# Fused attention and mixture of experts on one core: where the softmax is normalised, how the query blocks are built, and where attention leaves its outputs

**Trace summary.** How to read it: one execution, slowest core, us unless ns; L and a number is a source line. 1 busy time by engine, 2 the same in 40 slices (tenths; PEclk the granted TensorE clock), 3 DMA queues, 4 the chain that set the end, 5 groups by cost and what they waited for, 6 DMA issues and landing times.

```text
span 1154.3 us, 19540 instructions
## 1 busy us (share of the span) xinstructions
PE 1111.9 (96%) x5976; PEld 978.5 (85%) x5977; DVE 576.0 (50%) x1234; ACT 318.2 (28%) x720; POOL 337.3 (29%) x304
## 2 busy tenths in 40 slices
PE   7997999999999999999999999999999999999992
PEld 6886989999999999999987888888888888888881
DVE  6988425345254353443446744444444445445445
ACT  6887213143242331431353011110202020200300
POOL 0022794222022022010197033150606060603223
PEclk9999999999999999999999999999999999999997
DMA  7997436113013012010266134241515151313428
GB/s 187 253 269 205 130 110 217 76 55 110 1 55 112 1 58 89 1 56 1 72 230 219 46 100 130 72 162 39 188 45 190 37 190 46 127 45 103 142 62 302
DMA packets 100056, 130.91 MB, mean 113 GB/s; under 512 B 25457, under 2 KB 57601, under 8 KB 100001
## 3 DMA queue, kind: packets, MB, share of 16 engines
q1 hardware_dynamic: 80576, 77.49, 21.5%
q10 hardware_dynamic: 13600, 33.76, 9.1%
q0 software_dynamic: 5824, 18.95, 5.0%
HBM read 86.66 MB, written 43.52 MB: 113 GB/s over the span
## 4 chain that ended last, share of the span: by engine, by line
PE 81%; DVE 5%; POOL 5%; DMA 4%; issue 3%; ACT 1%; ACTq 1%; SPq 0%; POOLq 0%; DVEq 0%
PE bank L698 23%; PE bank L870 19%; PE bank L845 19%; PE bank L730 11%; PE bank L883 3%; POOL mlp_weights L513 2%; DVE mx L1204 2%; PE bank L857 2%; POOL token_rows_a L608 1%; PE bank L776 1%; DVE x_sb L997 1%; PE bank L671 1%; PE bank L646 1%; POOL mlp_weights L510 1%; DMA token_rows_b<-expert_rows,slots_u 1%
## 5 line engine op out<-in xcount | busy, mean ns | idle before, releaser
L698 PE MATMUL bank<-x_parts,mlp_weights 128*128 128x384 f32 x1704 | 311.5, 338 | 1.1 <-POOL mlp_weights L513 1.0
L698 PEld LDWEIGHTS bank<-x_parts,mlp_weights 128*128 128x128 f32 x1704 | 295.8, 188 | 6.8 <-issue 1.9
L870 PE MATMUL bank<-expert_parts,hT_high 128*128 (+1 forms) x688 | 216.7, 396 | 1.4 <-DVE hT_low L1487 1.4
L845 PE MATMUL bank<-expert_parts,xT_high 128*128 (+1 forms) x688 | 217.3, 397 | 0.0
L730 PE MATMUL bank<-mlp_weights,hidden_parts 128*128 128x512 f32 x648 | 160.6, 393 | 0.5 <-DVE hidden_parts L1267 0.5
L592 POOL TENSOR_TENSOR expert_parts<-raw_expert_a,expert_parts 128x512 fp32r<-128x512 f32 x64 | 81.4, 1306 | 261.2 <-ACT expert_parts L1124 261.2
L870 PEld LDWEIGHTS bank<-expert_parts,hT_high 128*128 128x128 f32 x688 | 126.2, 188 | 27.5 <-issue 1.7
L845 PEld LDWEIGHTS bank<-expert_parts,xT_high 128*128 128x128 f32 x688 | 126.1, 188 | 24.3
L730 PEld LDWEIGHTS bank<-mlp_weights,hidden_parts 128*128 128x128 f32 x648 | 120.5, 188 | 22.2 <-DVE hidden_parts L1267 1.1
L870 PE MATMUL bank<-expert_parts,hT_low 128*128 (+1 forms) x344 | 135.8, 395 | 0.0
L845 PE MATMUL bank<-expert_parts,xT_low 128*128 (+1 forms) x344 | 135.1, 393 | 0.0
(11 more groups left out here) (186 smaller groups left out, 1238.3 us busy)
## 6 DMA issues: line engine op xcount, KB each, us to landing
raw_expert_a<-in_w ACTq DMA_DIRECT2D x32, 512.0 KB, 3.8
raw_expert_b<-in_w ACTq DMA_DIRECT2D x32, 512.0 KB, 4.1
x_row<-routed_rows SPq DMA_DIRECT2D x43, 256.0 KB, 2.7
expert_rows<-y_row SPq DMA_DIRECT2D x43, 256.0 KB, 2.0
expert_rows<-zeros SPq DMA_DIRECT2D x4, 2304.0 KB, 12.9
v_sb<-in_v SPq DMA_DIRECT2D x32, 256.0 KB, 4.3
k_sb<-in_kT SPq DMA_DIRECT2D x16, 288.0 KB, 4.3
qbd<-in_qT SPq DMA_DIRECT2D x32, 144.0 KB, 3.7
```

The lines of the kernel that those rows point to most:

```text
L698: last = nc.tensor.matmul(bank[:, 0:CHUNK], w_sb[:, i, wp, at:at + P], xp[:, par, part, k, :], start=n == 0, stop=n == 3 * KB - 1)
L845: last = nc.tensor.matmul(ps[half][:, 0:512], (xTh, xTl)[xp][:, k, :], ew_sb[:, bass.ds(slot, 1), wp, k * F2 + half * 512:k * F2 + half * ...
L870: last = nc.tensor.matmul(ps[5][:, 0:D], (hTh, hTl)[hp][:, f, :], ew_sb[:, bass.ds(slot, 1), 2 + wp, f * D:(f + 1) * D].rearrange("p a n - ...
```

**Old kernel.**

| | before |
|---|---|
| time, median of three executions | 1160.8 us (1157.43 to 1162.57) |
| the profiled execution: its own time, its span | 1156.13 us, 1154.3 us |
| PE busy in the span | 1111.9 us (96%) |
| DVE, ACT, POOL busy in the span | 576.0, 318.2, 337.3 us |
| PE, DVE, ACT, POOL busy from 30 to 60 us | 29.64, 27.59, 26.63, 0.00 us |
| PE, DVE, ACT, POOL busy from 60 to 90 us | 27.98, 25.31, 27.22, 7.91 us |
| PE, DVE, ACT, POOL busy from 120 to 150 us | 29.82, 11.06, 6.74, 26.23 us |
| PE, DVE, ACT, POOL busy from 150 to 180 us | 29.02, 8.33, 4.51, 28.95 us |
| matmuls in 30 to 60, 120 to 150, 150 to 180, 210 to 240 us | 236, 161, 153, 174 |
| mean share of time in which the 16 DMA engines were busy, 30 to 60, 60 to 90 us | 0.91, 0.97 |
| granted PE clock until 1000 us | 1.00 |

**Task.**

```python
# q, k, v: (4, 8, 576, 64) float32, window 64
scores = 1.0 / np.sqrt(D) * np.matmul(q, k.transpose(0, 1, 3, 2))
rel = pos[:, None] - pos[None, :]
scores = np.where((rel >= 0) & (rel < window), scores, -1000000000.0)
scores = scores - np.max(scores, axis=-1, keepdims=True)
attn = np.exp(scores)
attn = attn / (np.sum(attn, axis=-1, keepdims=True) + 1e-09)
attn_out = np.matmul(attn, v)

# x = attn_out as (2304 tokens, 512)
rms = np.sqrt(np.mean(x * x, axis=-1, keepdims=True) + 1e-06)
xn = x / rms * rms_g
g = xn @ w_gate                                   # 512 -> 1536
x = (g * (1.0 / (1.0 + np.exp(-g))) * (xn @ w_val)) @ w_out

logits = x @ w_gate2 + np.log1p(np.exp(x @ w_noise)) * noise   # 8 experts
# each token goes to its two best experts: relu(x @ w1[e]) @ w2[e], mixed by softmax of the two
```

**Change tried.** POOL builds `qbd` from a plainly loaded q, scaled by 1/8 on one half of the partitions and by 0 on the other, so the scaling leaves the exponential and the negated maximum comes from one reduction. POOL also multiplies the probabilities by the reciprocals of their sums; the 1e-9 is a second column of the sums. Both halves of the output are copied by DVE, into a buffer `xT` on chip that lies where the last three MLP weight blocks will be; the first chunk is read from there. Scores rotate through three banks instead of two, the transpose comes three groups after the scores and the value product four. The squares, the inverse and the scaling of the first chunk are cut into smaller pieces and spread over more steps, and the early weight split is put between POOL's attention steps, four pieces in each round of six groups from round 3 on. Weight blocks 4 and 5 are loaded before the wait for the stores of x.

The core of the diff:

```diff
     qbd = att.take("qbd", [P, 2, NJ, P], F32)
+    q_sb = att.take("q_sb", [P, 2, S], F32)
     k_sb = att.take("k_sb", [P, 2, S], F32)
     v_sb = att.take("v_sb", [P, 2, 2, 4, P], F32)
     p_sb = att.take("p_sb", [P, 3, GROUP, P], F32)
     pT_sb = att.take("pT_sb", [P, 2, GROUP, P], F32)
-    x_sb = att.take("x_sb", [P, 2, S], F32)
-    mx = att.take("mx", [P, 3, 4], F32)
     nb = att.take("nb", [P, 3, 4], F32)
-    sm = att.take("sm", [P, 3, 4], F32)
+    sm = att.take("sm", [P, 3, GROUP, 2], F32)
     rs = att.take("rs", [P, 3, 4], F32)
+    half_scale = att.take("half_scale", [P, 2], F32)
...
+    X_BLOCK = FB - 3
+    assert PAIRS * TOKENS * 4 == (FB - X_BLOCK) * 2 * COLS * 4
+    xT = at("xT", [P, PAIRS * TOKENS], F32, W_OFF + X_BLOCK * 2 * COLS * 4)
+    sq_first = at("squares_first", [P, 2, CHUNK], F32, W_OFF + X_BLOCK * 2 * COLS * 4 - 2 * CHUNK * 4)
...
+        TO_T, TO_PV = 3, 4
+        SQUARE_ROUND, INVERSE_ROUND, SCALE_ROUND = LOOPS - 5, LOOPS - 3, LOOPS - 2
...
         def load_q(sp, n, par):
-            for h in range(2):
-                sp.dma_start(qbd[h * HALF:(h + 1) * HALF, par, :, h * HALF:(h + 1) * HALF],
-                             qT[n, h * HALF:(h + 1) * HALF, :].rearrange("p (j q) -> p j q", q=HALF)
-                             ).then_inc(qk_in[par], 16)
...
-        def store_item(sp, n, par):
-            sp.wait_ge(x_lower, GROUPS * n + GROUPS)
-            sp.wait_ge(x_upper, GROUPS * n + GROUPS)
-            sp.dma_start(xT_dram[bass.ds(n % PAIRS, 1), :, bass.ds((n // PAIRS) * S, S)].rearrange("k p t -> p (k t)"),
-                         x_sb[:, par, :]).then_inc(x_out[par], 16)
+        def store_item(sp, n):
+            k, b = n % PAIRS, n // PAIRS
+            at = CHUNK if b == 0 else 0
+            sp.wait_ge(x_done, 2 * GROUPS * n + 2 * GROUPS)
+            sp.dma_start(xT_dram[k, :, b * S + at:b * S + S],
+                         xT[:, k * TOKENS + b * S + at:k * TOKENS + b * S + S]).then_inc(x_saved, 16)
...
+            if n + 2 < ITEMS:
+                sp.wait_ge(qbd_ready, GROUPS + n)
+                load_q(sp, n + 2, par)
+                sp.wait_ge(qk_done, GROUPS * n + GROUPS)
+                load_k(sp, n + 2, par)
+            if 0 < n and n + 1 < ITEMS:
                 load_v(sp, n + 1, 1 - par, False)
-            if not (isinstance(n, int) and n == 0):
-                store_item(sp, n - 1, 1 - par)
+            if n >= 2:
+                store_item(sp, n - 2)
...
-            for n in range(PAIRS + 1):
+            for n in range(ITEMS):
                 sync_item(sp, n, n % 2)
-            sync_item(sp, PAIRS + 1, 1)
-            sp.wait_ge(x_out[0], 16 * (PAIRS // 2))
-            sp.wait_ge(x_out[1], 16 * (PAIRS // 2))
-            load_chunk(sp, 0)
-            for n in range(PAIRS + 2, ITEMS):
-                sync_item(sp, n, n % 2)
-                if n in (7, 9, 12, 14):
-                    load_block(sp, (7, 9, 12, 14).index(n))
-            store_item(sp, ITEMS - 1, 1)
+                if n in (3, 5, 11, 14):
+                    load_block(sp, (3, 5, 11, 14).index(n))
             FILL = -(-ETILES // (CHUNKS - 1))
-            sp.wait_ge(x_out[0], 16 * (ITEMS // 2))
-            sp.wait_ge(x_out[1], 16 * (ITEMS // 2))
+            for n in range(ITEMS - 2, ITEMS):
+                store_item(sp, n)
+            for i in (4, 5):
+                load_block(sp, i)
+            sp.wait_ge(x_saved, 16 * ITEMS)
...
+            def make_qbd(n, par, group=None):
+                js = slice(0, NJ) if group is None else slice(group * GROUP, group * GROUP + GROUP)
+                for h in range(2):
+                    op = nc.gpsimd.tensor_scalar(qbd[:, par, js, h * HALF:(h + 1) * HALF],
+                                                 q_sb[:, par, :].rearrange("p (j q) -> p j q", q=HALF)[:, js, :],
+                                                 half_scale[:, h:h + 1], None, ALU.mult)
+                op.then_inc(qbd_ready, 1)
+            def wait_qbd(n, par):
+                pool.wait_ge(q_in[par], 16 * (n // 2) + 16)
+                if not (isinstance(n, int) and n < 2):
+                    pool.wait_ge(qk_done, GROUPS * n - GROUPS)
+            def normalise(G, u):
+                pool.wait_ge(rs_ready, G + 1)
+                nc.gpsimd.tensor_tensor(p_sb[:, u % 3], p_sb[:, u % 3],
+                                        rs[:, u % 3, 0:GROUP].unsqueeze(2).to_broadcast([P, GROUP, P]), ALU.mult
+                                        ).then_inc(pn_ready, 1)
+            def steps(m, first):
+                early = 0
+                for u in range(U):
+                    G = m * U + u
+                    n, par = 2 * m + (u // GROUPS + 1), (u // GROUPS + 1) % 2
+                    making = u % GROUPS == 1 and not (isinstance(n, int) and n == ITEMS)
+                    if making:
+                        wait_qbd(n, par)
+                    if not first or u >= 1:
+                        normalise(G - 1, (u - 1) % U)
+                    if making:
+                        make_qbd(n, par)
+                    elif isinstance(m, int) and m >= EARLY_ROUND:
+                        n = 4 * (m - EARLY_ROUND) + early
+                        early += 1
+                        if n < EARLY_BLOCKS * EARLY_PIECES:
+                            split_early(n)
...
+            pool.wait_ge(scale_ready, 4)
+            pool.wait_ge(q_in[0], 16)
+            for g in range(GROUPS):
+                make_qbd(0, 0, g)
+            steps(0, True)
+            with pool.Fori(1, EARLY_ROUND) as m:
+                steps(m, False)
+            for m in range(EARLY_ROUND, LOOPS):
+                steps(m, False)
+            first_x_high((0, 1))
+            normalise(LOOPS * U - 1, U - 1)
+            first_x_high((2, 3))
...
+        SCORES = (ps[0], ps[1], ps[7])
         def pe_qk(pe, G, half, u):
             g, par = u % GROUPS, (u // GROUPS) % 2
-            s = ps[u % 2]
+            s = SCORES[u % 3]
             if g == 0:
-                pe.wait_ge(qk_in[par], 48 * half + 48)
-            if not (isinstance(G, int) and G < 2):
-                pe.wait_ge(exp_done, G - 1)
+                pe.wait_ge(k_in[par], 16 * half + 16)
+                pe.wait_ge(qbd_ready, 1 if isinstance(half, int) and half == 0 and par == 0 else 2 * half + (GROUPS + par))
+            elif isinstance(G, int) and G < GROUPS:
+                pe.wait_ge(qbd_ready, g + 1)
+            if not (isinstance(G, int) and G < 3):
+                pe.wait_ge(exp_done, G - 2)
             first = 0 if g == 0 else P
...
                 for u in range(U):
                     G = m * U + u
                     pe_qk(pe, G, m, u)
-                    if not first or u >= 2:
-                        pe_transpose(pe, G - 2, (u - 2) % U)
-                    if not first or u >= 3:
-                        pe_pv(pe, G - 3, m if u >= 3 else m - 1, (u - 3) % U)
-                    if summing and 1 <= u <= KB:
-                        pe_first_sum(pe, u - 1)
+                    if not first or u >= TO_T:
+                        pe_transpose(pe, G - TO_T, (u - TO_T) % U)
+                    if not first or u >= TO_PV:
+                        pe_pv(pe, G - TO_PV, m if u >= TO_PV else m - 1, (u - TO_PV) % U)
+                    if summing:
+                        n = G - U * SQUARE_ROUND
+                        if n % 2 == 1 and n < 2 * KB:
+                            pe_first_sum(pe, n // 2)
...
-                last = nc.scalar.activation(p_sb[:, b, a, :], ps[u % 2][:, a * P:(a + 1) * P], ACT.Exp,
-                                            bias=nb[:, b, a:a + 1], scale=SCALE, accum_out=sm[:, b, a:a + 1])
+                last = nc.scalar.activation(p_sb[:, b, a, :], SCORES[u % 3][:, a * P:(a + 1) * P], ACT.Exp,
+                                            bias=nb[:, b, a:a + 1], accum_out=sm[:, b, a, 0:1])
             last.then_inc(exp_done, 1)
...
-        def copy_out(eng, G, u, h, n, done):
-            g, par = u % GROUPS, (u // GROUPS) % 2
-            eng.wait_ge(pv_done, G + 1)
-            if g == 0 and not (isinstance(n, int) and n < 2):
-                eng.wait_ge(x_out[par], 16 * (n // 2))
-            src = ps[4 + u % 2][h * HALF:(h + 1) * HALF, 0:GROUP * P].rearrange(
-                "p (a h q) -> p a h q", a=GROUP, h=2)[:, :, h, :]
-            dst = x_sb[h * HALF:(h + 1) * HALF, par, g * GROUP * HALF:(g + 1) * GROUP * HALF].rearrange(
-                "p (a q) -> p a q", a=GROUP)
-            op = nc.scalar.copy if h == 0 else nc.vector.tensor_copy
-            op(dst, src).then_inc(done, 1)
+        def copy_out(dve, G, u, m):
+            g, par = u % GROUPS, u // GROUPS
+            dve.wait_ge(pv_done, G + 1)
+            for h in range(2):
+                src = ps[4 + u % 2][h * HALF:(h + 1) * HALF, 0:GROUP * P].rearrange(
+                    "p (a h q) -> p a h q", a=GROUP, h=2)[:, :, h, :]
```

(141 more changed lines are left out.)

110 lines of the change are left out of this document (52 added, 58 removed).

**Forecast.** DVE was taken to set attention's pace at 2.06 us a group, with PE close behind at 1.86. Gains of about 6 us from groups, 3 from q load and lags, 2 from weight loads: 1160.8 - 11 = 1150 us, range 1139 to 1163.

**After the run.** The edit cost 3.2% of the run time.

The changed kernel takes 1196.07 us (median of 8 executions, 1195.12 to 1198.59), against 1159.98 us for the kernel before in the same session. The ratio is 1.032, with a 95% interval of 1.0301 to 1.0338: it is slower by 3.2%. The profiled execution took 1195.93 us and has a span of 1194.0 us.

What follows compares the result with a forecast made beforehand.

Steps and rivals of the forecast that it cites:

- The step that failed: Attention: POOL's 4.4 us an item lies under PE's 5.6; in rounds 3 to 7 POOL sets about 2.0 us a group.
- The term that was mis-sized: POOL in attention: each 576-column query operation priced at about 0.7 us from a 512-column cast of 0.61 us, two an item.
- The strongest other side: Attention: POOL's product and query operations take half as long again, 2.5 us a group, about 1175 us; slower by over 0.5%: 0.14.
- the floor of PE: Steady attention: with DVE out of the way, a group can't take less than 1.86 us, against 2.06.
- the deeper lags relieve the rounds with the squares: Attention: plain q load and deeper lags relieve DMA engines, the start and rounds with squares and inverse, 3 us together.
- The 2 us in the first MLP chunk: First MLP chunk, which waits for weight blocks: issuing blocks 4 and 5 earlier gains 2 us.

**Why the prediction was wrong.**

I forecast 1150 us (1139 to 1163) for the change; it took 1196.07 us, where the kernel before takes 1159.98.

**The main cause** is the build of the block diagonal queries on GpSimd (POOL), and in it the place in POOL's program order. Each next block was built behind the normalisation of the current item's first group, so a ring went through scores, exponential, sums, product and 3.4 us of block building, and PE stood still at its end: 30.6 us in 11 waits, without the one for the very first block. An item took 8.1 to 10.3 us, although POOL had only 5.9 us of work in it (7.2 us with weight pieces). Up to the ordinary MLP code, which came 41.1 us later, PE stood still 29.5 us longer than in the kernel before, and the same number of matmuls took 11.6 us longer because the clock fell. With the same operations moved one step ahead, half before and half behind the product, and q loaded earlier for it, the kernel took 1160.53 us instead of 1196.07. With the queries loaded by DMA again and the rest of the change kept it took 1157.68 us, the same as the kernel before (ratio 0.9992, 0.9977 to 1.0007).

**The step that failed: a sum of POOL's work in the place of its chain.** I compared 4.4 us of work for POOL with 5.6 us of matmuls in an item and concluded that POOL isn't in the way in the rounds without weight pieces, and that it sets about 2.0 us a group in the others. Measured were 2.7 to 3.4 us a group. That comparison says what is possible, not what the order of the instructions allows. The diff showed that the block of the next item is made behind the product of this item's first group, and the profile before had durations for most of the ring: two groups of PE, maximum, sums, product, block. With the two query operations at my 0.7 us the ring would have been about 8.14 - 3.42 + 1.4 = 6.1 us by the measured item (an estimate), a little over the 5.5 us of PE and no worse than the 6.2 us of the kernel before. So the chain alone, at my prices, would have cost little; the next error made it long.

**The term that was mis-sized: the query operation, 1742 ns where I had about 0.7 us.** I took it from a cast of 512 columns (0.61 us), an instruction of another kind with one input. As a product with a broadcast column, with the same tiles and strides, the operation takes 1157 ns, and that change alone brought the kernel to 1172.2 us. The Trainium skill, GPSIMD Engine Reference, section "Engine selection", puts two-input operations on GpSimd at about half VectorE's speed and calls one-input ones roughly line rate. Here the product of 384 columns took 826 ns on POOL against 561 on DVE, 1.47 times as long, so that part agrees in direction; the operation with one input and a scalar from memory was slower than the two-input product, which that line doesn't foretell, and the measurement decides.

**The strongest other side named the right engine, but not the mechanism.** I named POOL's operations taking half as long again, so that POOL's work needs 2.5 us a group, with 1175 us. The product was cheaper than estimated (0.83 against 1.0 us), and the query operation 2.5 times as dear; together that is 5.9 us of work an item, 2.0 us a group, and below what I named. The rest of the item was waiting in the ring. That my 1175 us lies nearer to the result than my 1150 is in part luck.

**What I left out: the clock.** The kernel before had PE at 1.00 throughout attention. With a stop of 2.5 to 2.9 us in most items the granted clock fell to 0.84 to 0.94 as a mean, that is to 1.2 GHz in part of the time; behind such a stop a set of six matmuls took 1.33 to 1.49 us instead of 0.83, inside the ring. Ten matmuls that nothing reads, put into the stop in six of the eight rounds, brought the clock to 1.00 from 30 us on and the kernel from 1196.07 to 1187.69 us. Of the 36 us lost, about 8 are therefore the clock's. The Trainium skill, TensorE: Matmul & The Clock Gate, section "What's actually happening", says that the throttled state is the default and that activity releases it; this run agrees, with 1.00 instead of 0.84 between 120 and 150 us.

**Right, but worth nothing here: the floor of PE.** I said that DVE set the pace with 2.06 us a group, and that PE alone needs 1.86. Groups with no wait take 1.83 us in the changed kernel. The DMA engines are less busy too (0.46 to 0.56 against 0.91 to 0.97), without effect on the time, and part of that is the slower pace: in the variant that took 1156.48 us (see below) their share is 0.87 from 30 to 60 us and 0.65 from 60 to 90 us. How much the deeper lags gave wasn't measured by itself.

**Wrong in sign: "the deeper lags relieve the rounds with the squares".** PE now sums the squares of the first chunk in the step in which ACT makes them, behind that step's exponential, so it waits 1.2 us four times, and two groups take 5.8 us. With the sums one step later nothing changed while the wait for the query block covered it (1196.08 us); with the block also built earlier it gave 4.1 us (1160.53 to 1156.48).

**The two orders alone don't explain the miss of 1150.** With the block built earlier and the sums one step later the kernel takes 1156.48 us, 0.2% under the kernel before (ratio 0.9979, 0.9964 to 0.9995). Then POOL is busy in 30.00 of 30.00 us, and an item of the rounds with weight pieces takes 6.3 to 8.0 us, against 7.2 us for two query operations, three products and two weight pieces. So the amount of work is the next bound, close behind the order. That the cheaper form of the query operation and both orders together would reach about 1150 us is an estimate (1.17 us less for an item, in the 7 items that take over 7 us) and wasn't run.

**The 2 us in the first MLP chunk** through earlier weight loads are not shown: from the start of the ordinary MLP code to the end the changed kernel needs 1030.1 us against 1031.5, but its variants, with the same loads, scatter from 1029.8 to 1034.8.

**What to carry to other kernels.**

When work moves to an idle engine, follow the ring: what must be done before it in that engine's program order, and who waits for its end. A sum of busy times can be under the limit (here 5.9 us of work) while the ring takes 8 to 10 us; work that depends on nothing of the current step belongs ahead of the work that does. Price an operation from a row of the same engine and the same form of instruction, and if there is none, put the range around that price. And count a new periodic stop of PE twice, since the matmuls behind it may run at half clock, as they did here.

**What the runs showed of the hardware that I had not expected.**

- On POOL, an operation with a scalar from memory over 576 columns took 1742 ns, the two-input product with a broadcast column 1157 ns. The 192-column pieces took 757 and 498 ns.
- Ten matmuls more per item, in six of eight rounds, made the kernel 8.4 us faster, since the clock stayed at 1.00 from 30 us on instead of 0.84 to 0.94.
- Behind a stop of PE of 2.58 us the granted clock went to 0.50 for 3 us and came back to 1.00; behind one of 2.48 us it stayed at 1.00, behind another of 2.48 us it fell. With the shorter query operation the stops from 30 to 60 us were 1.3 to 1.9 us, and the clock there was 1.00.
- With the query operation 0.585 us shorter, twice an item, the kernel gained 23.9 us where the durations alone give 17.6; the higher clock goes with it.
